# Sliding-window attention by halves of a query tile, with 196 key columns each, ahead of two expert layers

### What does this kernel compute?

```python
def _attn_ref(q, k, v, n_sink, window):          # q, k, v: 2 x 8 x 768 x 64, n_sink 4, window 128
    scores = scale * np.matmul(q, k.transpose(0, 1, 3, 2))
    is_sink = pos[None, :] < n_sink
    rel = pos[:, None] - pos[None, :]
    in_window = (rel >= 0) & (rel < window)
    scores = np.where(is_sink | in_window, scores, -1e9)
    a = np.exp(scores - scores.max(-1, keepdims=True))
    a = a / (a.sum(-1, keepdims=True) + 1e-09)
    return np.matmul(a, v)

x = attention, heads side by side                # 1536 x 512
h = x @ w_in; x = (h - np.tanh(h)) @ w_out       # 512 -> 2048 -> 512
# then 8 experts of 512 -> 1024 -> 512, the two best of each row, weighed by a noisy gate
```

### What does the change do?

Each half of a query tile (64 rows) has its own keys: one block of 128 keys, which for the upper half are the tile before and for the lower half the tile itself, and one of 64 keys and the 4 sinks, which for the upper half are the first half of its own tile and for the lower half the second half of the tile before. The scores of a tile are 8 matmuls (4 in the first tile) of 64 dimensions by 64 queries, each on a quarter of the array. Mask and exponential run over 196 columns, where they ran over 256 or 260. A tile and head has two blocks to be turned, of 128 and 68 columns (the first tile only the first); nothing is added together or parted. The values of the wide block are 7 calls a pair, those of the half blocks 10 calls of 64 queries, from a second copy of the values by halves that ends in the sinks. The keys come from the host in halves with the sinks behind each; the first keys are loaded from ScalarE's queue; the w_in loads go with other pairs; there are 5 warming matmuls, not 7.

```diff
-WARM = 7
+WARM = 5
...
-    SEG = 3 * P + 2 * n_sink
-    KEYS = WIN + 2 * SEG
-    SC = WIN + 2 * n_sink
-    W0 = n_sink
+    HALVES = 2 * QT
+    HKEYS = D + n_sink
+    SEEN = P + HKEYS
+    SC = -(-SEEN // 16) * 16
...
-        kT = [part([KEYS]) for b in range(2)]
+        kT = [part([HALVES, HKEYS]) for b in range(2)]
...
-        sink_probs = [part([2, 4, SK]) for b in range(2)]
         v_rows = [part([QT, 2 * D]) for b in range(2)]
-        v_sink = [part([4, 2 * D]) for b in range(2)]
-        probsT_both = part([2, 2 * QT, P])
-        probsT = [probsT_both[:, u, :, :] for u in range(2)]
+        v_half = [part([HALVES - 2, 2 * D]) for b in range(2)]
+        wideT = part([2, QT * P])
+        halfT = part([2, (QT - 1) * P])
...
-        def cols(i):
-
-            return (W0 + P, P) if i == 0 else (W0, WIN) if i == 1 else (W0 * (i % 2), WIN + n_sink)
-
-        def keys(i):
-
-            return 0 if i < 2 else WIN + (i // 2 - 1) * SEG + (i % 2) * (n_sink + P)
+        def seen(i):
+
+            return P if i == 0 else SEEN
...
-                for j in range(4):
-                    sp.dma_start(v_sink[p % 2][SK * j:SK * j + n_sink, j, :], v[p, 0:n_sink, 0, :]
-                                 ).then_inc(v_loaded[p % 2], 16)
-
-            for rows, src in ((qT, q), (kT, k)):
-                sp.dma_start(rows[0][:, 0:WIN], src[0, :, 0:WIN]).then_inc(first_qk, 16)
-            sp.dma_start(kT[0][:, WIN:WIN + SEG], k[0, :, WIN:WIN + SEG]).then_inc(second_qk, 16)
-            sp.dma_start(kT[0][:, WIN + SEG:], k[0, :, WIN + SEG:]).then_inc(third_k, 16)
+                sp.dma_start(v_half[p % 2][0:D, 0::2, :], v[p, D:P, 0:QT - 1, :]).then_inc(v_loaded[p % 2], 16)
+                sp.dma_start(v_half[p % 2][0:D, 1::2, :], v[p, 0:D, 1:QT, :]).then_inc(v_loaded[p % 2], 16)
+                sp.dma_start(v_half[p % 2][D:HKEYS, :, :], v[p, 0:n_sink, 0:1, :].to_broadcast([n_sink, HALVES - 2, 2 * D])
+                             ).then_inc(v_loaded[p % 2], 16)
+
+            sp.dma_start(qT[0][:, 0:WIN], q[0, :, 0:WIN]).then_inc(first_qk, 16)
+            sp.dma_start(kT[0][:, 4:8, :], k[0, :, 4:8, :]).then_inc(second_qk, 16)
+            sp.dma_start(kT[0][:, 8:HALVES, :], k[0, :, 8:HALVES, :]).then_inc(third_k, 16)
...
-                if p <= CH + 1:
-                    load_w_in(p - 2)
+                if p in W_IN_PAIRS:
+                    load_w_in(W_IN_PAIRS.index(p))
...
             def normalise(p, half):
 
                 b = p % 2
-                lo, hi = max(2, 3 * half), 3 * half + 3
-
-                pool.wait_ge(exp_done, 2 * QT * p + QT * (half + 1))
-                own = probs[b][:, lo:hi, :, W0 + P:W0 + WIN].rearrange("p i u c -> p (i u) c")
-                back = probs[b][:, lo:hi, :, W0:W0 + P].rearrange("p i u c -> p (i u) c")
-                pool.tensor_tensor(own, own, back, ALU.add).then_inc(combined, 1)
+                lo, hi = max(1, 3 * half), 3 * half + 3
                 pool.wait_ge(inv_ready, 2 * p + half + 1)
                 if half == 0:
-                    second = probs[b][:, 1, :, W0:W0 + P]
-                    pool.tensor_tensor(second, second, row_inv[b][:, 2:4, None].to_broadcast([P, 2, P]), ALU.mult)
-                pool.wait_ge(combined, 2 * p + half + 1)
-                flat = probs[b][:, 3 * half:3 * half + 3, :, W0 + P:W0 + WIN].rearrange("p i u c -> p (i u) c")
-                pool.tensor_tensor(flat, flat, row_inv[b][:, 6 * half:6 * half + 6, None].to_broadcast([P, 6, P]),
+                    first = probs[b][:, 0, :, 0:P]
+                    pool.tensor_tensor(first, first, row_inv[b][:, 0:2, None].to_broadcast([P, 2, P]), ALU.mult)
+                rows = probs[b][:, lo:hi, :, 0:SEEN].rearrange("p i u c -> p (i u) c")
+                pool.tensor_tensor(rows, rows, row_inv[b][:, 2 * lo:2 * hi, None].to_broadcast([P, 2 * (hi - lo), SEEN]),
                                    ALU.mult).then_inc(probs_ready, 1)
-                for i in range(lo, hi):
-                    at = 0 if i % 2 == 0 else W0 + WIN
-                    last = pool.tensor_tensor(sink_probs[b][:, :, i - 2, 0:n_sink], probs[b][:, i, :, at:at + n_sink],
-                                              row_inv[b][:, 2 * i:2 * i + 2, None].to_broadcast([P, 2, n_sink]), ALU.mult)
-                last.then_inc(sinks_ready, 1)
...
-                at, w = cols(i)
+                w = seen(i)
                 act.wait_ge(scores_masked, 2 * (QT * p + i) + u + 1)
-                act.activation(probs[b][:, i, u, at:at + w], scores[r][:, u, at:at + w], ACT.Exp,
+                act.activation(probs[b][:, i, u, 0:w], scores[r][:, u, 0:w], ACT.Exp,
...
             def probs_out(p, g):
 
                 act.wait_ge(turned, 6 * p + 2 * g + 1)
-                if g < 2:
-                    act.copy(probsT[g][:, 0:3, :].rearrange("p a q -> p (a q)"),
-                             turn_bank[0][:, 0:3 * P]).then_inc(probs_act, 1)
-                else:
-                    act.copy(probsT_both[:, :, 2 * QT - 1, :],
-                             turn_bank[0][:, 0:2 * P].rearrange("p (u q) -> p u q", u=2)).then_inc(probs_act, 1)
+                act.copy(wideT[:, :, g * WIN:(g + 1) * WIN],
+                         turn_bank[0][:, :].rearrange("p (u c) -> p u c", u=2)).then_inc(probs_act, 1)
...
+            act.dma_start(kT[0][:, 0:4, :], k[0, :, 0:4, :]).then_inc(first_qk, 16)
...
-                dve.tensor_tensor_reduce(scores[at_tile % 3][:, u, at:at + w],
-                                         score_bank[2 * (i % 2) + u][:, at:at + w],
-                                         m[:, at:at + w] if i >= 2 else m[:, :],
+                dve.tensor_tensor_reduce(scores[at_tile % 3][:, u, 0:w], score_bank[2 * (i % 2) + u][:, 0:w], m[:, :],
...
-                if p == 0 and g == 0:
-                    dve.wait_ge(turn_masks_ready, 2)
                 dve.wait_ge(turned, 6 * p + 2 * g + 2)
-                n = 2 if g == 0 else 3
-                home = probsT_both[:, :, 3:5, :] if g == 0 else (
-                    probsT[g - 1][:, 5:11, :].rearrange("p (i l) q -> p i l q", l=2))
-                both_parts = turn_bank[1][:, 0:n * P].rearrange("p (i q) -> p i q", q=P)
-                dve.tensor_tensor(home, both_parts[:, :, None, :].to_broadcast([P, n, 2, P]),
-                                  turn_mask[:, None, :, :].to_broadcast([P, n, 2, P]), ALU.mult).then_inc(probs_dve, 1)
+                lo, hi = max(1, 2 * g), 2 * g + 2
+                dve.tensor_copy(halfT[0:HKEYS, :, (lo - 1) * P:(hi - 1) * P],
+                                turn_bank[1][0:HKEYS, 0:2 * (hi - lo) * P].rearrange("p (u c) -> p u c", u=2)
+                                ).then_inc(probs_dve, 1)
...
-                at, w = cols(i)
-                for u in range(2):
-                    if at_tile >= 2:
-
-                        pe.wait_ge(scores_masked, 2 * (at_tile - 2) + u + 1)
-                    rows = slice(D * u, D * u + D)
-                    pe.matmul(score_bank[2 * (i % 2) + u][:, at:at + w], qT[b][rows, i * P:(i + 1) * P],
-                              kT[b][rows, keys(i):keys(i) + w], start=True, stop=True).then_inc(scores_ready, 1)
+                for wide in (True, False):
+                    for half in range(2):
+                        for u in range(2):
+                            if at_tile >= 2 and wide and half == 0:
+
+                                pe.wait_ge(scores_masked, 2 * (at_tile - 2) + u + 1)
+                            rows, queries = slice(D * u, D * u + D), slice(D * half, D * half + D)
+                            lhs = qT[b][rows, i * P + D * half:i * P + D * half + D]
+                            home = score_bank[2 * (i % 2) + u]
+                            if wide:
+                                t = 0 if i == 0 else i - 1 + half
+                                last = pe.matmul(home[queries, 0:P].rearrange("q (h k) -> q h k", h=2), lhs,
+                                                 kT[b][rows, 2 * t:2 * t + 2, 0:D], start=True, stop=True,
+                                                 skip_group_check=True)
+                            elif i > 0:
+                                last = pe.matmul(home[queries, P:SEEN], lhs, kT[b][rows, 2 * i - half, :],
+                                                 start=True, stop=True, skip_group_check=True)
+                            if half == 1 and wide == (i == 0):
+                                last.then_inc(scores_ready, 1)
 
             def turn_probs(p, g):
                 b = p % 2
                 if p == 0 and g == 0:
                     pe.wait_ge(consts_ready, 1)
                 pe.wait_ge(probs_ready, 2 * p + 1)
-                if g == 2:
-                    pe.wait_ge(sinks_ready, 2 * p + 2)
-
-                def own(i, u):
-                    return probs[b][:, i, u, W0 + P:W0 + WIN]
-
-                def sinks(u):
-                    return sink_probs[b][:, u, :, :].rearrange("p a b -> p (a b)")
```

(195 more changed lines are left out.)

### What did one profiled run look like?

The page is one execution under the profiler, slowest core; times in us unless marked ns, Lnnn a source line. Parts: engine busy times, 40 slices in busy tenths (PEclk is TensorE's granted clock), DMA queues, the critical chain, the costliest instruction groups (busy, mean ns, idle before and its releaser), DMA issues.

```text
span 696.6 us, 12379 instructions
## 1 busy us (share of the span) xinstructions
PE 687.4 (99%) x3496; PEld 560.1 (80%) x3497; DVE 367.1 (53%) x831; ACT 214.4 (31%) x503; POOL 443.8 (64%) x280
## 2 busy tenths in 40 slices
PE   7999999999999999999999999999999999999997
PEld 5777788888888888888887888888888888888885
DVE  6788532222353224542476665656556566565654
ACT  7899442222332223222341211211112111121111
POOL 8899879500003100039869889979994999976372
PEclk9999999999999999999999999999999999999999
DMA  8565485000112101145283698597877887867677
GB/s 240 176 207 218 159 305 208 1 0 1 24 26 82 52 0 22 26 151 194 85 333 111 202 309 279 176 315 223 264 267 243 269 280 265 269 194 220 200 245 259
DMA packets 89602, 123.61 MB, mean 177 GB/s; under 512 B 26848, under 2 KB 55648, under 8 KB 89056
## 3 DMA queue, kind: packets, MB, share of 16 engines
q1 hardware_dynamic: 47616, 65.77, 29.6%
q10 hardware_dynamic: 38112, 44.84, 19.2%
q0 software_dynamic: 3840, 12.59, 5.6%
HBM read 81.74 MB, written 39.32 MB: 174 GB/s over the span
## 4 chain that ended last, share of the span: by engine, by line
PE 93%; ACT 3%; DVE 2%; DMA 0%; issue 0%; SPq 0%; DVEq 0%; ACTq 0%
PE bank L1861 24%; PE bank L1816 23%; PE bank L1677 19%; PE bank L1729 19%; PE bank L1632 3%; ACT arena L896 2%; PE bank L1594 2%; PE bank L1623 2%; PE bank L1828 1%; DVE arena L1164 1%; DMA arena<-in_k 0%; DVE arena L1186 0%; PE bank L1744 0%; PE bank L1839 0%; ACT arena L909 0%
## 5 line engine op out<-in xcount | busy, mean ns | idle before, releaser
L753 POOL TENSOR_TENSOR ring<-ring_raw,ring 128x2048 fp32r<-128x2048 f32 x32 | 147.7, 4617 | 2.5
L1861 PE MATMUL bank<-ring,hidT_hi 128*128 (+1 forms) x448 | 138.3, 390 | 0.0
L813 POOL DMA_INDIRECT sorted_x<-y_rows,arena x24 | 23.5, 979 | 173.4 <-issue 93.3
L751 POOL TENSOR_TENSOR ring<-ring_raw,ones 128x2048 fp32r<-128x2048 f32 x32 | 115.3, 3603 | 22.6 <-DMA ring_raw<-in_moe_w 22.6
L1816 PE MATMUL bank<-ring,xsT_hi 128*128 x464 | 124.5, 390 | 0.2 <-DVE xsT_lo L1371 0.2
L1729 PE MATMUL bank<-gated_hi,w_out_sb 128*128 128x512 f32 x384 | 118.4, 390 | 0.0
L1816 PEld LDWEIGHTS bank<-ring,xsT_hi 128*128 128x128 f32 x464 | 86.9, 188 | 18.9 <-issue 1.1
L1861 PEld LDWEIGHTS bank<-ring,hidT_hi 128*128 128x128 f32 x448 | 83.9, 188 | 17.4
L1237 DVE TENSOR_TENSOR bank<-bank,arena 128x512 f32<-128x512 f32 x48 | 33.4, 696 | 103.8 <-ACT arena L963 103.5
L1861 PE MATMUL bank<-ring,hidT_lo 128*128 (+1 forms) x224 | 87.2, 389 | 0.0
L1729 PEld LDWEIGHTS bank<-gated_hi,w_out_sb 128*128 128x128 f32 x384 | 71.9, 188 | 14.9
(11 more groups left out here) (226 smaller groups left out, 994.4 us busy)
## 6 DMA issues: line engine op xcount, KB each, us to landing
ring_raw<-in_moe_w SPq DMA_DIRECT2D x48, 512.0 KB, 5.6
hid_by_lane<-hid ACTq DMA_DIRECT2D x28, 512.0 KB, 4.1
hid_lanes<-hid_by_lane ACTq DMA_DIRECT2D x28, 512.0 KB, 4.5
ring_raw<-in_moe_w SPq DMA_DIRECT2D x8, 1024.0 KB, 6.4
sorted_y<-ys ACTq DMA_DIRECT2D x30, 256.0 KB, 3.9
xs<-sorted_x ACTq DMA_DIRECT2D x100, 64.0 KB, 3.4
sorted_y<-zeros SPq DMA_DIRECT2D x1, 4864.0 KB, 25.8
arena<-in_k SPq DMA_DIRECT2D x7, 520.0 KB, 6.2
```

The lines of the kernel that those rows point to most:

```text
L751: pool.tensor_tensor(hi, raw, one_like(raw), ALU.mult).then_inc(rounded, 1)
L753: ins = pool.tensor_tensor(lo, raw, hi.bitcast(F32), ALU.subtract)
L813: pool.indirect_dma_start(out=sorted_x[:, :], out_offset=bass.IndirectOffsetOnAxis(ap=row_at[k][:, kk:kk + 1], axis=0), in_=y_rows_all[:, ...
L1861: last = pe.matmul(bank[into][:, :], x[:, c * P:(c + 1) * P], ring[:, bass.ds(at * 2 * WE + (w + CH * FE + c * DM), DM)], start=c == 0 and ...
```

### How fast was the old version?

| what | value |
|---|---|
| the profiled execution: time, span | 698.35 us, 696.6 us |
| TensorE busy (matmul), share of the span | 687.4 us, 99% |
| VectorE, ScalarE, GpSimd busy | 367.1, 214.4, 443.8 us |
| granted TensorE clock, mean | 0.999 |
| attention: first load lands, first matmul of the next layer in the chain | 4.64 us, 75.71 us |
| chain of waits by engine over the span | TensorE 93%, ScalarE 3%, VectorE 2% |
| chain from 17 to 51 us and from 73 us on | TensorE |
| chain from 6 to 17 us and from 55 to 73 us | mostly ScalarE (exponentials, copies) |
| one turn (one pair), from the same point of the chain to the next: 55.67 to 64.53 us | 8.86 us |
| in a turn of the chain: six tiles' scores | 0.85 + 1.08 + 1.08 us, two tiles each |

### What was predicted before the run?

TensorE was taken to bound mid-attention, with ScalarE close behind capping the gain and leading the last turns. Seven turns at 0.3 us and half a microsecond in the start made about 2.5 us: 696.8 us, between 692.5 and 702.5.

### What happened to the run time?

Run time stayed within half a per cent, up by 0.46%.

The kernel became slower: a median of 701.74 us (20 runs) against 698.28 us before (20 runs), ratio 1.0046 with an interval of 1.0038 to 1.0055. The runs also lie further apart: 699.35 to 704.92 us, before 697.35 to 700.48. The profiled execution has a span of 698.9 us, 2.3 us more than before.

The account below looks back on a forecast made before the run.

Parts of the forecast that it names:

- whatever TensorE sheds moves the whole later chain: Mid-attention: time TensorE sheds there moves the whole later chain, which is TensorE's, with the gain capped by ScalarE.
- The sum for TensorE: TensorE's mid-attention turn: turnings +0.8 us, scores 3.0 to 2.4, values 3.6 to 3.1; 8.4 us against 8.9.
- The strongest way to the other side: Small matmuls, bound by weight loads or mode changes, do not shrink: value calls cost 1.2 us more a turn, about 706 us.
- ScalarE's floor: ScalarE's limit on a turn: shorter exponentials save 0.5 us, wider copies give back 0.3, allowing some 8.1 to 8.6 us.
- the half microsecond that was counted: Gain forecast in the kernel's start, where exponentials lead: half a microsecond.

### Why was the prediction wrong?

**The main cause, left out of the forecast:** the change brings a second copy of the values from memory, 340 KB a pair beside 384, through the same queue of loads, and delays what stands behind it. With that copy left out and everything else as changed, the kernel took 694.38 us, 0.6% less than the kernel before (ratio 0.992 to 0.996); with it, it took 701.74, 0.46% more. The copy cost about 1.06% of 698 us, some 7.4 us, and turned a gain of 4.2 us into a loss of 3.2.

**Where most of that went:** to the keys of the third pair of heads. They were issued at 15.67 us, and at 11.58 without the copy; the six issues of the copy for the first two pairs take 3.94 us of the queue's time. The kernel before issued them at 12.17: it had eight small loads in the place of those six (3.55 us), but the three noise loads behind took 1.83 us to issue and not 5.37. So TensorE, through with its work at 17.7 us, stood 3.24 us, until 20.96, and then ran for about 3.4 us at a granted clock of 0.50, which costs half of that: some 4.9 us together. With these keys moved ahead of the second pair's values and the router's loads, and nothing else, the kernel gained 5.4 us and was 0.31% faster than before (0.9955 to 0.9983). The rest lies later: with the first layer's weight loads put back at their old pairs the kernel was level with the one before (1.0002), and with both moves it took 0.9948 of it, nearly what it takes without the copy.

**The failed step** is "whatever TensorE sheds moves the whole later chain": it holds only if the data are there. The sum counted the compute engines and put the new loads at nothing. The 0.5 us a turn was gained in mid-attention, and then spent on waiting for a load.

**The sum for TensorE was right in its parts.** It was that a turn falls from 8.9 to 8.4 us: six more turnings (3.0 us in all), scores from 3.0 to 2.4, values from 3.6 to 3.1. Measured were 2.9, 2.4 and 2.86 us, with TensorE busy 8.14 us of a turn. That the turn itself, 8.35 us, meets the 8.4 so closely is in part luck: TensorE worked a little less than was counted and stood 0.2 us, mostly for VectorE, which was not counted. A call of 64 query columns costs about 0.14 us where one of 128 costs 0.24: the second half of the values, 2 calls of 128 and 8 of 64, took 1.59 us, and (1.59 - 2 x 0.24) / 8 is 0.14. Two tiles' scores took 0.83 us (27.40 to 28.23), where they took 1.08. The Trainium skill, "TensorEngine Tiling (Array Packing)", section "Overview", counts a 64x64 setting as four independent tiles; the scores agree: four records of 128 columns, one on each quarter, took 0.11 to 0.19 us together, and one turning of 128 columns on the whole array 0.15.

**The strongest way to the other side was named wrongly.** It was that small matmuls would not shrink with their columns and that the time would be about 706 us. They did shrink. The time ended on that side for another reason, which could have been looked for: the new loads and their place in the queue were in the diff. That 701.74 us still lies within the stated 692.5 to 702.5 is luck, since that end of the range stood for slow matmuls.

**ScalarE's floor** was put at 8.1 to 8.6 us a turn. In mid-attention the count came out: ScalarE was busy 8.10 us in a turn, 8.31 before. For the last turns, each with two roundings of weights, it was too low: without the second copy one took 8.87 us, and 8.86 in the kernel before, so no gain is left there. The start, where exponentials lead, gained more than the half microsecond that was counted: the first values began at 16.37 us, 17.84 before.

**What stays open:** for what TensorE stood 1.70 us in the middle of its value matmuls at 69 us, where the program has no wait. Such stands (2.53, 0.69 and 1.24 us the longest) are also in the profiles with the keys moved ahead, with the weight loads back and with both, and not in that of the kernel without the copy, whose instruction stream is as long. The traces point to a late fetch of instructions. Beside the loads they record packets of a kind "instruction", those of 16 KB on queue 8. Nine stands, short and long, come at only three places of TensorE's program (behind 722, 847 and 1,224 matmul records), and in each of them TensorE goes on 1.2 to 1.6 us after the end of such a packet (69.42 and 70.78 us for the one of 1.70). Without the copy the last such packet ended 2.4 to 3.8 us before TensorE came to these places, and it did not stand. No run changed the fetch alone, so this is not shown as the cause. Nor was it told apart whether the number of packets or the bytes of the copy slow the queue: a run in which one load of 68 partitions took the place of three was slower still (716.49 us), for a reason of its own.

### What carries over to other kernels?

When a change makes data arrive twice or in other pieces, list the loads in the order in which one queue issues them and ask which of those behind is needed first; a load that an engine will wait for goes ahead of those that are needed late. A kernel that lives from one engine being busy 99% of the time has no slack for a late load, so a gain in arithmetic makes it need its data earlier than before. Try the loads apart from the arithmetic, by leaving them out once: that showed here in one run that the change itself was worth 0.6%. With the loads in another order, and none left out, 0.52% could be had (ratio 0.9948).

### What did the runs show of the hardware that was not expected?

- How long the issue of a load lasts depends on what is under way: the same three noise loads of 16 KB took 1.83 us before (mean DMA share meanwhile 0.63), 4.50 without the second copy (0.85), 5.37 after (1.01), and 11.04 with the copy in one load of 68 partitions.
- While loads of 68 partitions with 5 KB each were under way, the DMA engines were in places only a quarter busy (share 0.24 to 0.27, 97 to 103 GB/s); one such load stood in the chain for 17.15 us, about half of it while other loads kept the share at about 1.
- TensorE's stands without a wait of the program, of 0.08 to 2.53 us, each ended 1.2 to 1.6 us after the end of a 16 KB packet of the kind "instruction".
- The runs lay further apart with the second copy: 699.35 to 704.92 us in 20 runs, 697.35 to 700.48 in 20 runs before, 694.12 to 695.1 in four runs without it. Four runs are few, so that the copy's traffic is the cause is not shown.
